# Gate rows in four parts, with one cast for both operands' high parts and i minus m on GpSimd

### What does this kernel compute?

```python
def _attn_ref(q, k, v, i_gate, f_gate, o_gate):      # B, H, S, D = 2, 8, 768, 40
    ...
    for t in range(S):
        m_new = np.maximum(f_gate[:, :, t] + m, i_gate[:, :, t])
        f_stab = np.exp(f_gate[:, :, t] + m - m_new)
        i_stab = np.exp(i_gate[:, :, t] - m_new)
        m = m_new
        C = f_stab[:, :, None, None] * C + i_stab[:, :, None, None] * np.einsum('bhd,bhe->bhde', vt, kt)
        n = f_stab[:, :, None] * n + i_stab[:, :, None] * kt
        h_tilde = np.einsum('bhde,bhe->bhd', C, qt)
        denom = np.maximum(np.abs(np.einsum('bhd,bhd->bh', n, qt)[:, :, None]), 1.0)
        y[:, :, t] = 1.0 / (1.0 + np.exp(-o_gate[:, :, t])) * h_tilde / denom
...
x = attn_out as [B, S, H * D]
u = x + mix over tokens;   x = u + relu(u @ w_ch1) @ w_ch2          # 320 -> 1536 -> 320
u = x + real(fft2(x));     out = u + relu(layer_norm(u) @ w_ch1) @ w_ch2   # 320 -> 1280 -> 320
```

### What was edited?

The gate rows come in four parts: chunk 0, chunk 1, chunks 2 and 3, chunks 4 and 5. Their inputs come in three transfers, with the second behind the keys and queries of chunk 0 and the third behind those of chunk 1. A now lies in rows 0 to 39 of a tile `g_ab` and the sources in rows 64 to 103, so that one ScalarE cast (`gates_hi`) makes the high parts of both; the VectorE cast and the two narrow ScalarE casts are gone. GpSimd computes i - m. The repeated pattern of R and L for chunk 0 comes from VectorE, that of chunk 1 from ScalarE; `roles` is loaded first on ScalarE's queue. The memsets of kq swap engines. Warm-up is four products. Part 2 of the gate rows is made as a whole after group 1, part 3 in the slots after groups 2 to 5.

```diff
-WARM_UP = 7
+WARM_UP = 4
-GATE_PARTS = [(0, 2 * CH), (2 * CH, 4 * CH), (4 * CH, S)]
-PART_OF = [0, 0, 1, 1, 2, 2]
+GATE_PARTS = [(0, CH), (CH, 2 * CH), (2 * CH, 4 * CH), (4 * CH, S)]
+PART_OF = [0, 1, 2, 2, 3, 3]
+HI_ROWS = 64 + GR
-GATE_AT = {1: (0,), 2: (1, 2), 3: (3, 4, 5), 4: (6,), 5: (7, 8)}
+GATE_AT = {1: (0, 1, 2, 3, 4, 5, 6), 2: (7,), 3: (8, 9, 10), 4: (11,), 5: (12, 13)}
...
 # SyncE's queue
+            load_gates(0)
             load_qk(0)
+            load_gates(1)
             load_kv(0)
+            load_qk(1)
+            load_gates(2)
+            sp.dma_start(sel_raw..., a["sel"]).then_inc(ld_sel, 16)
             load_o(0)
-            load_qk(1)
             load_kv(1)
...
 # ScalarE
             def gates_hi(part):
                 cols = slice(*GATE_PARTS[part])
                 act.wait_ge(gate_step, gates_at(part, 4))
-                act.activation(AB[0][0:H, cols], g_A[0:H, cols], ACT.Copy).then_inc(ah_done, 1)
-
-            def sources_hi(part):
-                cols = slice(*GATE_PARTS[part])
-                act.wait_ge(gate_step, gates_at(part, 7))
-                act.activation(AB[0][64:64 + H, cols], f32(g_bh[0:H, cols]), ACT.Copy).then_inc(ab_hi, 1)
+                act.activation(AB[0][0:HI_ROWS, cols], g_ab[0:HI_ROWS, cols], ACT.Copy).then_inc(ab_hi, 1)
...
                 if n == 0:
+                    gates_hi(1)
                     select()
-                if n == 0:
+                if n == 1:
+                    spread(1)
                     gate(0)
-                if n == 1:
-                    gates_hi(1)
                 if n == 2:
-                    sources_hi(1)
+                    gates_hi(2)
                 if n == 5:
-                    gates_hi(2)
-                if n == 6:
-                    sources_hi(2)
+                    gates_hi(3)
                 if n == 7:
-                    act.activation(g_ah[32:32 + H, :], g_A[32:32 + H, :], ACT.Copy).then_inc(ah_done, 1)
-                    act.activation(AB[1][0:H, :], g_A[32:32 + H, :], ACT.Copy).then_inc(ab_hi, 1)
-                    act.activation(AB[1][64:64 + H, :], f32(g_bh[32:32 + H, :]), ACT.Copy).then_inc(ab_hi, 1)
+                    act.activation(AB[1][0:HI_ROWS, :], g_ab[0:HI_ROWS, :], ACT.Copy).then_inc(ab_hi, 1)
...
 # VectorE
+            dve.wait_ge(ld_roles, 16)
+            dve.tensor_copy(R[:, 0], roles[:, 0:4]...).then_inc(rl_ready[0], 1)
+            dve.tensor_copy(L[:, 0], roles[:, 4:6]...).then_inc(rl_ready[0], 1)
...
+                elif step == 4:
+                    ready(3)
+                    dve.wait_ge(im_done, part + 1)
+                    dve.tensor_tensor(g_ab[64:HI_ROWS, cols], g_im[:, cols], g_ab[0:GR, cols],
+                                      ALU.subtract).then_inc(gate_step, 1)
+                elif step == 5:
+                    ready(4)
+                    dve.wait_ge(ab_hi, part + 1)
+                    dve.tensor_tensor(AB[0][32:32 + H, cols], g_ab[0:H, cols], f32(AB[0][0:H, cols]),
+                                      ALU.subtract).then_inc(gate_step, 1)
...
-            for step in range(9):
+            for step in range(7):
                 gate_rows(0, step)
...
             spread_rows(0)
-            spread_rows(1)
+            for step in range(3):
+                gate_rows(1, step)
...
-            dve.wait_ge(ld_gates2, 16)
-            for step in range(4):
-                gate_rows(1, step)
             for n in range(NG // 2):
                 scores(n)
                 if n == 0:
-                    for step in range(4, 9):
+                    for step in range(3, 7):
                         gate_rows(1, step)
+                    spread_rows(1)
                 rest(n)
                 for step in GATE_AT.get(n, ()):
-                    gate_rows(2, step)
+                    gate_row(step)
...
 # GpSimd
+            def gate_sources(part):
+                cols = slice(*GATE_PARTS[part])
+                pool.wait_ge(gate_step, gates_at(part, 0))
+                pool.tensor_tensor(g_im[:, cols], g_i[:, cols], g_m[:, cols], ALU.subtract).then_inc(im_done, 1)
```

More of the change, by code:

```diff
@@ L152, in build @@
     g_f, g_i = g_fi[:, 0], g_fi[:, 1]
-    g_m, g_A = [at(f"g_{n}", R_H + 26624 + 3072 * j, [GR, S]) for j, n in enumerate("mA")]
-    g_ah = at("g_ah", R_H + 20480 + 3072 * 4, [GR, S], F32R)
-    g_bh = at("g_bh", R_X1 + 6144, [GR, S], F32R)
+    g_m, g_x = [at(f"g_{n}", R_H + 26624 + 3072 * j, [GR, S]) for j, n in enumerate("mx")]
+    g_im = at("g_im", R_X1 + 6144, [GR, S])
+    g_ab = at("g_ab", R_H + 20480 + 3072 * 4, [P, S])
     g_reset = at("g_reset", R_X1 + 3072, [GR, S])
@@ L246, in build @@
     sem = nc.alloc_semaphore
-    ld_gates, ld_gates2, ld_const, ld_sel = sem("ld_gates"), sem("ld_gates2"), sem("ld_const"), sem("ld_sel")
+    ld_gates, ld_const, ld_sel = [sem(f"ld_gates{n}") for n in range(3)], sem("ld_const"), sem("ld_sel")
+    ld_roles = sem("ld_roles")
     ld_o = [sem("ld_o0"), sem("ld_o1")]
@@ L264, in build @@
     Upart_done = sem("Upart_done")
[L265 to L268, removed]
+    gate_step, reset_ready, ea_ready, ab_hi, im_done = (
+        sem("gate_step"), sem("reset_ready"), sem("ea_ready"), sem("ab_hi"), sem("im_done"))
+    const_ready, mask_done, zero_ready, ab_zero = (
+        sem("const_ready"), sem("mask_done"), sem("zero_ready"), sem("ab_zero"))
+    rl_ready = [sem("rl_ready0"), sem("rl_ready1")]
     clear = [sem("clear0"), sem("clear1")]
@@ L292, in build @@
     ln_step, std_done, un_done = sem("ln_step"), sem("std_done"), sem("un_done")
-    GATES = 10 + 9 * 2 + 2
+    GATES = 7 * len(GATE_PARTS)
     def gates_at(part, n):
-        return n + 1 if part == 0 else 10 + 9 * (part - 1) + n
+        return 7 * part + n + 1
     def p_bank(n):
@@ L388, in _, with load_gates @@
         def _(sp):
-            sp.dma_start(g_fi[:, :, 0:2 * CH], a["fi"][:, :, 0:2 * CH]).then_inc(ld_gates, 16)
-            sp.dma_start(g_fi[:, :, 2 * CH:S], a["fi"][:, :, 2 * CH:S]).then_inc(ld_gates2, 16)
+            def load_gates(n):
+                cols = (slice(0, CH), slice(CH, 2 * CH), slice(2 * CH, S))[n]
+                sp.dma_start(g_fi[:, :, cols], a["fi"][:, :, cols]).then_inc(ld_gates[n], 16)
             def load_qk(cc):
@@ L468, in reload @@
                              x2_d[b].rearrange("(j2 j1) d -> j2 j1 d", j1=NC)[:, 0:4]).then_inc(ld_x2[b], 16)
+            load_gates(0)
             load_qk(0)
+            load_gates(1)
             load_kv(0)
+            load_qk(1)
+            load_gates(2)
+            sp.dma_start(sel_raw[:, :, :].rearrange("p g m -> p (g m)"), a["sel"]).then_inc(ld_sel, 16)
             load_o(0)
-            load_qk(1)
             load_kv(1)
@@ L476, in _ @@
             load_o(1)
+            sp.dma_start(turned_rows[:, :], a["turned"]).then_inc(ld_rows, 16)
             load_piece(sp, 0)
@@ L858, in _ @@
         def _(act):
+            act.dma_start(roles[:, :], a["roles"]).then_inc(ld_roles, 16)
             act.dma_start(ident[:, :], a["ident"]).then_inc(ld_const, 16)
-            act.dma_start(roles[:, :], a["roles"]).then_inc(ld_const, 16)
             act.dma_start(mask_raw[:, :], a["mask"]).then_inc(ld_const, 16)
-            act.dma_start(turned_rows[:, :], a["turned"]).then_inc(ld_rows, 16)
-            act.dma_start(sel_raw[:, :, :].rearrange("p g m -> p (g m)"), a["sel"]).then_inc(ld_sel, 16)
-            act.wait_ge(ld_const, 48)
+            act.wait_ge(ld_roles, 16)
             def pattern(t):
                 act.activation(R[:, t], roles[:, 0:4].unsqueeze(2).to_broadcast([P, 4, CH]),
-                               ACT.Copy).then_inc(rl_ready, 1)
+                               ACT.Copy).then_inc(rl_ready[t], 1)
                 act.activation(L[:, t], roles[:, 4:6].unsqueeze(2).to_broadcast([P, 2, CH]),
-                               ACT.Copy).then_inc(rl_ready, 1)
+                               ACT.Copy).then_inc(rl_ready[t], 1)
             def select():
@@ L883, in gates_hi @@
                 cols = slice(*GATE_PARTS[part])
-                if part == 0:
-                    act.wait_ge(ab_zero, 2)
                 act.wait_ge(gate_step, gates_at(part, 4))
-                act.activation(AB[0][0:H, cols], g_A[0:H, cols], ACT.Copy).then_inc(ah_done, 1)
-            def sources_hi(part):
-                cols = slice(*GATE_PARTS[part])
-                act.wait_ge(gate_step, gates_at(part, 7))
-                act.activation(AB[0][64:64 + H, cols], f32(g_bh[0:H, cols]), ACT.Copy).then_inc(ab_hi, 1)
+                act.activation(AB[0][0:HI_ROWS, cols], g_ab[0:HI_ROWS, cols], ACT.Copy).then_inc(ab_hi, 1)
             def spread(cc):
@@ L898, in spread @@
                 if cc < 2:
-                    act.wait_ge(rl_ready, 2 * cc + 2)
-                act.wait_ge(gate_step, gates_at(PART_OF[c], 8) if b == 0 else GATES)
-                act.wait_ge(ab_hi, PART_OF[c] + 1 if b == 0 else len(GATE_PARTS) + 2)
+                    act.wait_ge(rl_ready[cc], 2)
```

(91 more changed lines are left out.)

### What did one profiled run look like?

The page is one execution under the profiler, slowest core; times in us unless marked ns, Lnnn a source line. Parts: engine busy times, 40 slices in busy tenths (PEclk is TensorE's granted clock), DMA queues, the critical chain, the costliest instruction groups (busy, mean ns, idle before and its releaser), DMA issues.

```text
span 367.0 us, 6131 instructions
## 1 busy us (share of the span) xinstructions
PE 358.5 (98%) x2339; PEld 347.4 (95%) x2339; DVE 194.4 (53%) x423; ACT 152.4 (42%) x323; POOL 129.2 (35%) x128
## 2 busy tenths in 40 slices
PE   8899999999999999999999999999999999999996
PEld 3788898999999999999999999999999999999996
DVE  7878764555343352144951686447934784431321
ACT  4678798889573232011341244505305302320310
POOL 6248878988988000010035300734414100000000
PEclk9999999999999999999999999999999999999999
DMA  7968999862434000003032100614051101001001
GB/s 155 249 178 227 239 297 280 208 192 55 147 99 138 20 0 0 20 28 121 1 109 71 56 0 8 226 54 162 2 161 38 36 2 54 0 20 36 1 18 38
DMA packets 18753, 34.36 MB, mean 94 GB/s; under 512 B 2637, under 2 KB 7893, under 8 KB 18725
## 3 DMA queue, kind: packets, MB, share of 16 engines
q1 hardware_dynamic: 17652, 32.40, 31.4%
q0 software_dynamic: 352, 1.31, 1.3%
q10 hardware_dynamic: 720, 0.27, 0.3%
HBM read 29.35 MB, written 4.62 MB: 93 GB/s over the span
## 4 chain that ended last, share of the span: by engine, by line
PE 90%; DVE 4%; ACT 3%; issue 2%; DMA 1%; ACTq 0%; DVEq 0%
PE ps L722 32%; PE ps L699 25%; PE ps L582 5%; PE ps L702 4%; PE ps L701 4%; PE ps L658 3%; PE ps L831 3%; PE ps L636 3%; PE ps L558 2%; PE ps L675 2%; PE ps L567 2%; PE ps L592 2%; PE ps L807 1%; PE ps L538 1%; PE ps L555 1%
## 5 line engine op out<-in xcount | busy, mean ns | idle before, releaser
L1015 ACT ACTIVATE h_hi<-ps 128x384 fp32r<-128x384 f32 x88 | 43.2, 491 | 117.9 <-PE ps L702 117.8
L1262 DVE SCALAR_TENSOR_TENSOR h_lo<-ps,h_hi 128x384 fp32r<-128x384 f32 x88 | 48.8, 555 | 54.5 <-ACT h_hi L1015 54.1
L1268 DVE TENSOR_TENSOR xt<-ps,xt 128x320 f32<-128x320 f32 x24 | 11.8, 490 | 65.6 <-PE ps L722 65.6
L722 PE MATMUL ps<-ch_hi,h_hi 128*128 128x320 f32 x144 | 45.1, 313 | 0.0
L722 PE MATMUL ps<-ch_hi,h_lo 128*128 128x320 f32 x144 | 44.5, 309 | 0.0
L722 PE MATMUL ps<-ch_lo,h_hi 128*128 128x320 f32 x144 | 44.5, 309 | 0.0
L722 PE MATMUL ps<-m_hi,h_hi 128*128 128x320 f32 x120 | 37.3, 311 | 0.0
L722 PE MATMUL ps<-m_hi,h_lo 128*128 128x320 f32 x120 | 37.1, 309 | 0.0
L722 PE MATMUL ps<-m_lo,h_hi 128*128 128x320 f32 x120 | 37.1, 309 | 0.0
L699 PE MATMUL ps<-uT_hi,ch_hi 128*128 128x384 f32 x96 | 32.5, 338 | 0.3 <-DVE xt L1444 0.3
L699 PE MATMUL ps<-uT_lo,ch_hi 128*128 128x384 f32 x96 | 32.1, 335 | 0.0
(11 more groups left out here) (165 smaller groups left out, 867.8 us busy)
## 6 DMA issues: line engine op xcount, KB each, us to landing
ch_raw<-in_ch SPq DMA_DIRECT2D x11, 384.0 KB, 6.2
vk<-in_vk SPq DMA_DIRECT2D x12, 328.0 KB, 4.9
raw<-in_kq SPq DMA_DIRECT2D x16, 240.0 KB, 3.6
m_raw<-in_m SPq DMA_DIRECT2D x11, 320.0 KB, 4.5
kq<-in_kq SPq DMA_DIRECT2D x16, 192.0 KB, 5.5
og<-in_o SPq DMA_DIRECT2D x12, 160.0 KB, 5.2
x_scratch<-xt SPq DMA_DIRECT2D x12, 160.0 KB, 2.2
out<-xt SPq DMA_DIRECT2D x12, 160.0 KB, 1.8
```

The lines of the kernel that those rows point to most:

```text
L722: mm = pe.matmul(bank, h[hx][:, f, i * P:(i + 1) * P], w[wx][:, f], start=(f == 0 and hx == 0 and wx == 0), stop=(f == FCH[k] - 1 and hx = ...
L1015: act.activation(h[0][:, f], h_bank(k, f), ACT.Relu).then_inc(hhi_done, 1)
L1262: dve.scalar_tensor_tensor(out=h[1][:, f], in0=h_bank(k, f), scalar=0.0, in1=f32(h[0][:, f]), op0=ALU.max, op1=ALU.subtract).then_inc(hlo_ ...
L1268: dve.tensor_tensor(xt[:, tile], o_bank(n), xt[:, tile], ALU.add).then_inc(o_done, 1)
```

### What were the times without the change?

| | before |
|---|---|
| median of 3 runs | 369.14 us (369.01 to 369.37) |
| profiled execution | 368.92 us, span 367.0 us |
| PE busy | 358.5 us (98% of the span) |
| DVE busy | 194.4 us (53%) |
| ACT busy | 152.4 us (42%) |
| POOL busy | 129.2 us (35%) |

### What was predicted before the run?

TensorE was taken as the bound, busy 98% of the span, with only its start improvable. An earlier start of 1.8 us, a lead of about 2 us at chunk 2, gave 369.1 - 2.0 = 367.1 us, range 366.0 to 368.7.

### Faster or slower?

Run time went up by 1.5%.

The changed kernel takes 374.50 us (median of 6 runs, 374.09 to 376.01) against 369.26 us before: 1.0148 times as long, 95% interval 1.0123 to 1.0172. It is slower by 5.2 us. The profiled execution took 374.64 us with a span of 372.8 us.

What follows compares the result with a forecast made beforehand.

Steps and rivals of the forecast that it cites:

- TensorE is full but for the first microseconds, and only the start can change.: Whole span: TensorE busy for 98%, so outside the first microseconds nothing in the change can help much.
- as I had said of a lead: Later stages: they keep TensorE full and pass a lead through, unless a transfer or GpSimd's low parts hold it.
- The chain of chunk 0 takes 3.4 us from 4.02 us, TensorE starts at 7.5 us.: VectorE chain after the gates land: halved columns, 3.4 us from 4.02; TensorE starts near 7.5 us, 1.8 us earlier.
- A lead of about 2 us at chunk 2.: Start of chunk 2: chunk 1 waits for gate rows and spread until about 12.4 us, shrinking the lead to about 2 us.
- Part 2 made in one piece takes some of the slack.: Gate rows of chunks 2 and 3 on VectorE: made in one piece, they take some slack; no size given.
- Fewer casts on ScalarE save part of the 0.84 and 0.43 us near 33 us.: Chain near 33 us: two wide ScalarE casts fewer save part of the 0.84 and 0.43 us there.
- The other side: transfers and part 2 make groups 1 to 3 wait, 370.0 us.: Rival, groups 1 to 3: crowded chunk 1 transfers and part 2's seven steps outweigh the gain, near 370.0 us; slower 0.05.

### Why was the prediction wrong?

I had forecast 367.1 us (366.0 to 368.7), faster by 2 us; the kernel took 374.5 us, 5.2 us slower than 369.26 us. The main cause: dividing the gate rows made those of chunks 2 and 3 late on VectorE, and with the two casts joined ScalarE, which works in order, waited for late VectorE steps with exponentials behind it, so that TensorE stood idle for 3.00 us and for 2.25 us, and from inside the first gap on its granted clock was 0.50, from about 20 to 27 us. Undoing the division, with seven warm-up products and the first rows made as before, and putting the last part's cast one group later gave 368.56 us, 0.9984 times the kernel before (0.9974 to 0.9994), with the joint cast, i minus m on GpSimd and the new order of the other loads all kept.

The account, one thing taken away after another (medians): the changed kernel 374.50 us; with the last part's cast behind group 6 371.36 us, which is 3.1 us; with twelve unused products filling the first gap as well 369.97 us, another 1.4 us, the clock; with three parts and the late cast, unfilled, 368.56 us, another 1.4 us, what the first wait costs beyond the lead that the division buys.

The first 3.1 us is not all the second wait. Up to that cast, at about 33 us, the two programs are the same, yet the one with the late cast was already 1.06 us ahead at 30 us, since its clock was low for 3.4 us and the changed kernel's for 6.8 us. Executions at a like clock give the wait alone: at a mean granted clock of 0.991 the changed kernel took 374.36 and 374.64 us and the one with the late cast 373.16 us, and with the first gap filled, at 1.000, one execution took 371.40 us with the early cast, and 369.90 to 370.23 us were taken with the late one. So the second wait is worth about 1.4 us. The changed kernel with its first gap filled took that 371.40 us where its clock stayed up throughout, 3.1 us less than the changed kernel's median: by this one execution the low clock is the largest share, about 3.1 us of the 5.9, and each of the two waits is worth about 1.4 us. Why the low clock lasted twice as long in one kernel as in the other, these runs do not show.

Point by point:

- *TensorE is full but for the first microseconds, and only the start can change.* Right for what could be gained, wrong for what could be lost. The start was bound by VectorE and ScalarE up to about 40 us; a reordering there can open gaps, and it did. What stood at 37 us (5.45 us behind) was passed on to the end (5.8 us), as I had said of a lead.
- *The chain of chunk 0 takes 3.4 us from 4.02 us, TensorE starts at 7.5 us.* Mis-sized. It began at 4.50 us, behind VectorE's new pattern copies, of which that of 128x512 took 1.45 us, beside GpSimd's memsets. From there to the end of the spread at 8.28 us it took 3.8 us, and TensorE started at 8.38 us: 0.9 us gained, not 1.8.
- *A lead of about 2 us at chunk 2.* The values of group 0 led by 2.20 us, but chunk 1's gate rows and spread, forecast for 12.4 us, were ready at 13.23 us and held its logarithms to 13.28 us, a lead of 1.00 us, and at chunk 2 it was a lag of 1.47 us.
- *Part 2 made in one piece takes some of the slack.* This is the step that failed. I took it for slack without summing it. The division puts one more pass of seven steps on VectorE ahead of chunk 2: in the kernel before, chunks 2 and 3 were the second pass and began at 10.16 us, in the changed one they are the third and began at 13.66 us. With the spread they ended at 20.07 us, and group 4 started at 21.25 us. About 1.5 us of this pass was VectorE held up beside GpSimd (its fifth step took 1.31 us, at other places 0.42). With the division undone group 4 started at 18.96 us. It was not only a matter of where these steps stand: put ahead of the scores of group 1, they made those late instead (a wait of 2.8 us, 375.53 us).
- *Fewer casts on ScalarE save part of the 0.84 and 0.43 us near 33 us.* The casts did become fewer (busy 148.4 for 152.4 us), but no run shows a gain from it, and here the prediction failed a second time: the joint cast brought the second wait of 2.25 us, as its input is finished only by the fifth step, while the cast before needed the fourth. With this cast one group later the wait was gone and the time fell by 3.1 us, some 1.4 us of it for the wait.
- *The other side: transfers and part 2 make groups 1 to 3 wait, 370.0 us.* Part 2 was the right suspect, but my price of 0.9 us over the kernel before held only a small part of the 5.2 us that its wait, the clock and the second wait came to. The transfers were not: no wait of TensorE in the changed kernel is for one. That the granted clock would fall was nowhere in the sum, and it was the largest share.

### What carries over to other kernels?

When rows are cut into smaller parts for an earlier start, count the whole passes that the busy helper engine makes before each later consumer, not only the first one: here an extra pass of seven short steps cost more than the start gained, part of it because its steps ran beside GpSimd's. When two casts become one, the joint cast waits for the later of the two inputs; on an engine that works in order, look at what stands behind it, and place it by that. Price an idle gap of TensorE with the slow products behind it: here filling a gap of 3.0 us gave 1.4 us where the clock had been low for 3.4 us, and it was low for 6.8 us in the changed kernel.

### What did the runs show of the hardware?

- **VectorE behind GpSimd.** An instruction of VectorE with two operands in SBUF took 3.72 us in place of 0.68 us when it began 0.17 us after the first of five GpSimd instructions without a gap between them (the first four from 27.15 to 30.50 us). It was held for the length of the first four and ended 0.54 us after them; the fifth then took 1.31 us, where the same instruction takes 0.87 us later on. The same in three kernels (3.72, 3.72, 3.73 us, and 1.31, 1.31, 1.32 us for the fifth). In the changed kernel the fifth gate step took 1.31 us for 0.42 us beside a GpSimd instruction from 16.12 to 17.66 us. VectorE's scores, with one operand in PSUM, took 0.67 us in the kernel before while GpSimd ran (17.22 us). The Trainium skill ("SBUF — State Buffer", "Who interferes with whom") states that a VectorE instruction with two SBUF inputs contends with a GpSimd one that reads SBUF, that the port pair they share is an exclusive lock, and that the order of issue decides who blocks. The traces agree as to who waits, and add that the wait need not be for one instruction: here it lasted through four. Why VectorE came in ahead of the fifth, they don't show.
- **An order that depends on speed.** Moving the source step of the last part forward gave 371.20 us in a kernel whose clock was low behind the first gap. With that gap filled the same move gave 373.25 us: in its trace, at the full clock up to there, the R rows of chunk 3 fell behind GpSimd's start and took 3.73 us. A measured gain of such a move need not survive a faster neighbour.
- **The clock's fall varies.** Two kernels with the same program up to that point had the same gap of 2.8 us ahead of 18.6 us. In both the first five steps of the gate rows of chunks 2 and 3 stood ahead of the scores of group 1; the second had the source step of the last part moved forward as well, which comes later. Their windows of 18 to 20 us, in that order (granted clock third from the end):

```profile
18.00:20.00 2.00, 1.42 (x3) 1.17 (x4) 1.91 (x4) 1.16 (x4) 0.00 (x0) 0.50 0.22 64
```

```profile
18.00:20.00 2.00, 1.42 (x9) 1.32 (x10) 1.91 (x4) 1.16 (x4) 0.00 (x0) 1.00 0.19 60
```

In the first the clock was at 0.50 and in the second at 1.00. In the six runs of the kernel with the late cast the mean granted clock was 0.995 in five (371.09 to 371.87 us) and 0.991 in one (373.16 us). Gaps of 2.45 and 2.46 us in two other kernels, at 26.6 and 28.0 us, were followed by 0.50 from about 30 to 34 us in the one and by 1.00 in the other. What decides it, these runs don't show.
